# Routing moved to steps 4 to 8, and the column softmax weights turned in blocks by VectorE and moved by sixteen transfers

### What is the reference?

```python
# attention: x (8, 8, 512, 64), state (8, 8, 32, 64), all float32
a  = softmax(scale * x @ state.T)          # over the 32 states
xread = a @ state
a2 = softmax(scale * state @ x.T)          # over the 512 tokens
sread = a2 @ x
t = concat([xread, sread], axis=2)         # 8 blocks of 512 + 32 tokens, 512 wide
# dense layer: w_in (512, 2048), w_out (2048, 512)
h = t @ w_in;  y = maximum(0.01 * h, h) @ w_out
# routed layer: 8 experts, w1 (512, 1024), w2 (1024, 512), top 1
e = argmax(y @ w_gate);  gate = softmax(y @ w_gate)[e];  eom = sigmoid(y @ w_output_gate)[e]
out = gate * eom * (relu(y @ w1[e]) @ w2[e])
```

### What does the change do?

The weights of blocks 1 to 7 are no longer flipped by TensorE. VectorE turns `a2T` in step 9 in blocks of 32 by 32 into `a2_blocks` (in the memory of the `aT_lo` buffer that is next to be written), SyncE moves the blocks in 16 transfers back into `a2T`, and `read_states` takes its weights there. Block 0 keeps the flip. The routing is moved from steps 5 to 14 to steps 4 to 8 (the rows of `route_slots` stay in 14), the last value block is made in step 9 instead of 10, and the clears are issued behind the moves and the `stT` load.

```diff
+        aT_lo_at = cursor[0]
         aT_lo = [at(f"aT_lo{n}", [P, 2, S], f32r) for n in range(2)]
+        a2_blocks = [at(f"a2_blocks{n}", [P, 16, 2, NS], fp32, offset=aT_lo_at + 8 * S * n) for n in range(2)]
         win = at("win", [P, DC, FF1], fp32)
         wout_hi = at("wout_hi", [P, F1, DM], f32r)
...
@@ -261,6 +264,8 @@
         def win_chunk(f):
             return win[:, :, P * f:P * f + P].rearrange("p (i j) n -> p i j n", i=2)
 
+        a2_rows = a2T[:, :, :].rearrange("p g s -> p (g s)").rearrange("p (t c n) -> p t c n", t=4, c=DC)
+
         def blocks_of(r):
...
@@ -309,6 +314,13 @@
                 for k in range(4):
                     sp.dma_start(wg_blocks[NS * k:NS * k + NS, :].rearrange("p (q n) -> p q n", q=4 * DC)[:, :, WG * (k % 2):WG * (k % 2) + WG],
                                  w_gates.rearrange("(q j) n -> j q n", j=NS)).then_inc(wg_blocks_in, 16)
+
+            def move_a2(a):
+                sp.wait_ge(a2_blocks_ready, 2 * a)
+                for c in range(DC):
+                    blocks = a2_blocks[a % 2][NS * c:NS * c + NS].rearrange("p (t q) g n -> p t q (g n)", t=4)
+                    for q in range(DC):
+                        sp.dma_start(a2_rows[NS * q:NS * q + NS, :, c, :], blocks[:, :, q, :]).then_inc(a2_rows_in, 16)
 
             first_xT = xT_in[0:1].rearrange("o c p s -> p (o c) s")
...
@@ -334,14 +346,16 @@
                 if b + 2 < B:
                     sp.wait_ge(scT_ready, b + 2)
                     load_XT(b + 2)
+                move_a2(b + 1)
+                if b + 2 < B:
+                    sp.wait_ge(v_ps, NV * b + NV)
+                    load_stT(b + 2)
+                    if b == 0:
+                        load_wg_blocks()
                     clear_pair(b, 3 * b)
                     clear_pair(b, 3 * b + 1)
-                    sp.wait_ge(v_ps, NV * b + NV)
-                    load_stT(b + 2)
                     sp.wait_ge(sread_ps, b + 2)
                     load_x(b + 2)
-                    if b == 0:
-                        load_wg_blocks()
                     if 3 * b + 2 < PAIRS:
                         clear_pair(b, 3 * b + 2)
...
@@ -565,14 +579,19 @@
                 last.then_inc(a2_ps, 1)
 
             def read_states(a):
-                pe.wait_ge(a2_ready, 2 * a + 2)
+                if a == 0:
+                    pe.wait_ge(a2_ready, 2)
+                    weights = a_flat
+                else:
+                    pe.wait_ge(a2_rows_in, 16 * DC * DC * a)
+                    weights = a2T[:, :, :].rearrange("p g s -> p (g s)")
                 pe.wait_ge(X_in_s, 16 * a + 16)
                 for u in range(2):
                     for t in range(4):
                         for i in range(2):
                             c = 2 * u + i
                             q = 2 * P * t + 2 * NS * c
-                            last = pe.matmul(aux[0][D * i:D * i + D, P * u:P * u + P], a_flat[:, q:q + 2 * NS], X[:, t, P * c:P * c + P],
+                            last = pe.matmul(aux[0][D * i:D * i + D, P * u:P * u + P], weights[:, q:q + 2 * NS], X[:, t, P * c:P * c + P],
                                              start=(t == 0), stop=(t == 3))
                 last.then_inc(sread_ps, 1)
...
@@ -691,19 +710,22 @@
             def beside_down(b, f):
 
                 a, r = b + 1 if b < B - 1 else None, b - 1 if b > 0 else None
-                if f == 3 and r is not None:
-                    if b < B:
-                        pe.wait_ge(v_lo_done, v_count(b, 1, 1))
-                    else:
-                        pe.wait_ge(v_lo_done, v_count(B - 1, NV - 1, 1))
+                if f == 3 and r is not None and b < B:
+                    pe.wait_ge(v_lo_done, v_count(b, 1, 1))
+                    logit_parts(r)
+                elif f == 4 and b == B:
+                    pe.wait_ge(v_lo_done, v_count(B - 1, NV - 1, 1))
                     logit_parts(r)
                 elif f == 5 and r is None:
                     read_states(0)
-                elif f == 4 and r is not None:
+                elif f == 5 and b < B:
+                    ranks(r, 4)
+                elif f == (4 if b < B else 5) and r is not None:
                     flip_parts(r)
                 elif f == 6 and b < B:
                     if r is not None:
                         pe.wait_ge(lg_copied, r + 1)
+                        pe.wait_ge(rank_read, r + 2)
                     else:
                         pe.wait_ge(sread_kept, 1)
                         pe.wait_ge(v_lo_done, v_count(b, 1, 1))
@@ -711,23 +733,19 @@
                 elif f == 7 and a is not None:
                     pe.wait_ge(v_lo_done, v_count(b, 2, 1))
                     scores_T(a)
-                elif f == 10 and b < B:
+                elif f == 9 and b < B:
                     if a is not None:
                         pe.wait_ge(sc_turned, 2 * a)
                         pe.wait_ge(exp2_done, 2 * a + 2)
                     else:
                         pe.wait_ge(v_lo_done, v_count(b, 2, 1))
                     make_v(b, 3)
-                elif f == (11 if b < B else 8) and r is not None:
-                    if b < B:
-                        pe.wait_ge(v_lo_done, v_count(b, 3, 0))
+                elif f == 8 and b == B:
                     ranks(r, 4)
                 elif f == 12 and a is not None:
                     pe.wait_ge(v_lo_done, v_count(b, 3, 1))
                     if r is not None:
                         pe.wait_ge(rank_read, r + 2)
-                    flip_a2(a, 0, aux[0])
-                    flip_a2(a, 1, aux[1])
                 elif f == 13 and a is not None:
                     read_states(a)
...
 
-            def move_sent(r):
+            def move_sent(r, tiles):
                 act.wait_ge(sent_ready, r + 1)
-                for t in range(4):
+                for t in tiles:
                     for k in range(4):
                         last = act.copy(sent_by_tile[NS * k:NS * k + NS, t, :], sent_by_block[NS * t:NS * t + NS, k, :])
-                last.then_inc(sent_moved, 1)
+                last.then_inc(sent_moved, len(tiles))
 
             def exp_gates(r, tiles):
...
@@ -917,10 +935,14 @@
 
             def beside_g(b, f):
                 a, r = b + 1 if b < B - 1 else None, b - 1 if b > 0 else None
-                if r is not None and f == 4:
+                if r is not None and f == (4 if b < B else 5):
                     keep_parts(r)
-                elif a is not None and f in (9, 10):
-                    exp_rows(a, f - 9)
+                elif a is not None and f in (9, 11):
+                    exp_rows(a, f // 2 - 4)
+                elif r is not None and b < B and f == 8:
+                    move_sent(r, (0,))
+                elif b == B and f in (9, 10):
+                    move_sent(r, (2 * f - 18,))
 
             def g_step(b, f):
...
@@ -982,10 +1004,10 @@
                         exp_T(0, 0)
                         exp_T(0, 1)
                     if r is not None:
-                        if f == 7:
+                        if f == (5 if b < B else 7):
                             exp_gates(r, 4)
-                    if b < B and f in (2, 6, 10) and (b, f) != (0, 2):
-                        keep_v(b, (f + 2) // 4)
+                    if b < B and f in (2, 6, 9) and (b, f) != (0, 2):
+                        keep_v(b, (f + 3) // 4)
                     if a is not None:
                         if f == 7:
                             exp_T(a, 0)
@@ -996,8 +1018,10 @@
                             a_hi(a, 1)
                         elif f == 15:
                             keep_v(a, 0)
-                    if r is not None and f == (12 if b < B else 9):
-                        move_sent(r)
+                    if r is not None and b < B and f == 8:
+                        move_sent(r, (1, 2, 3))
+                    elif b == B and f in (9, 10):
+                        move_sent(r, (2 * f - 17,))
                     if b == B - 1 and f == 8:
                         states_hi()
...
@@ -1145,6 +1169,10 @@
             def turn_rows(a, g):
                 dve.wait_ge(a_ready, 2 * a + g + 1)
                 dve.transpose(scT[:, g, :], a_buf[:, g, :]).then_inc(a_turned, 1)
+
+            def turn_a2(a, g):
+                dve.wait_ge(a2T_ready, 2 * a + g + 1)
+                dve.transpose(a2_blocks[a % 2][:, :, g, :], a2T[:, g, :].rearrange("p (k n) -> p k n", n=NS)).then_inc(a2_blocks_ready, 1)
 
             def keep_a2(a, g, of):
...
@@ -1165,6 +1193,8 @@
                 last.then_inc(sread_kept, 1)
 
             def a_lo(a, g):
+                if a > 0 and g == 0:
+                    dve.wait_ge(a2_rows_in, 16 * DC * DC * a)
                 dve.wait_ge(aT_hi_done, 2 * a + g + 1)
                 dve.tensor_tensor(aT_lo[a % 2][:, g, :], scT[:, g, :], aT_hi[a % 2][:, g, :].bitcast(fp32), ALU.subtract).then_inc(aT_lo_done, 1)
...
@@ -1176,11 +1206,9 @@
```

(72 more changed lines are left out.)

### What did one profiled run look like?

One profiled execution on the slowest core, in us unless ns is written; L12 is line 12 of the kernel. 1 busy time (PEld: TensorE's weight loads), 2 busy tenths in 40 slices (PEclk: granted clock), 3 DMA queues, 4 the chain that ended last, 5 costly groups with the idle time before them and its releaser, 6 DMA issues.

```text
span 1108.4 us, 18680 instructions
## 1 busy us (share of the span) xinstructions
PE 1087.0 (98%) x6738; PEld 884.5 (80%) x6739; DVE 649.4 (59%) x1471; ACT 407.0 (37%) x856; POOL 200.9 (18%) x298
## 2 busy tenths in 40 slices
PE   6999999999999999999999999999999999999997
PEld 3777777777777777777777889899988989888895
DVE  7785585765855765857755577654333336376342
ACT  4444343433443533434434555141111124244121
POOL 1000011020020020110200304522222233333331
PEclk9999999999999999999999999999999999999999
DMA  9498396594791992910132101556121123644110
GB/s 341 141 303 238 95 305 180 161 299 120 229 294 56 294 284 78 288 61 1 39 77 76 58 2 58 141 159 181 38 57 47 47 58 77 179 96 138 41 54 25
DMA packets 75124, 150.03 MB, mean 135 GB/s; under 512 B 13343, under 2 KB 14623, under 8 KB 75040
## 3 DMA queue, kind: packets, MB, share of 16 engines
q1 hardware_dynamic: 61808, 115.47, 36.9%
q0 software_dynamic: 13248, 33.71, 10.2%
HBM read 131.24 MB, written 92.01 MB: 201 GB/s over the span
## 4 chain that ended last, share of the span: by engine, by line
PE 89%; DVE 6%; DMA 2%; ACT 2%; issue 1%; DVEq 0%; POOL 0%; SPq 0%; ACTq 0%; POOLq 0%
PE bank L524 28%; PE bank L526 27%; PE bank L525 27%; PE bank L557 3%; PE bank L575 1%; DMA raw<-w_dram 1%; PE bank L596 1%; DVE w_lo L1368 1%; PE bank L535 1%; PE bank L564 1%; DVE gT_lo L1202 0%; DVE g_buf L1192 0%; PE bank L783 0%; ACT w_hi L973 0%; DMA stT<-stT_in_dram 0%
## 5 line engine op out<-in xcount | busy, mean ns | idle before, releaser
L524 PE MATMUL bank<-wout_lo,gT_hi 128*128 128x512 f32 x544 | 213.4, 392 | 0.0
L526 PE MATMUL bank<-wout_hi,gT_hi 128*128 128x512 f32 x544 | 212.0, 390 | 0.0
L525 PE MATMUL bank<-wout_hi,gT_lo 128*128 128x512 f32 x544 | 211.8, 389 | 0.0
L939 ACT CAST gT_hi<-g_buf 128x512 fp32r<-128x512 f32 (+1 forms) x144 | 86.0, 597 | 174.7 <-DVE g_buf L1192 174.7
L1192 DVE TENSOR_TENSOR g_buf<-g_buf,bank 128x512 f32<-128x512 f32 (+1 forms) x144 | 93.8, 652 | 92.3 <-ACT g_buf L931 91.7
L524 PE MATMUL bank<-xgT_lo,w_hi 128*128 128x256 f32 x512 | 144.6, 282 | 0.9 <-DVE w_lo L1368 0.5
L526 PE MATMUL bank<-xgT_hi,w_hi 128*128 128x256 f32 x512 | 143.8, 281 | 0.0
L525 PE MATMUL bank<-xgT_hi,w_lo 128*128 128x256 f32 x512 | 143.8, 281 | 0.0
L1202 DVE TENSOR_TENSOR gT_lo<-g_buf,gT_hi 128x512 fp32r<-128x512 f32 (+1 forms) x144 | 95.1, 661 | 64.9 <-ACT gT_hi L939 63.4
L417 POOL DMA_INDIRECT rows_dram<-y_buf,row_i x34 | 34.4, 1012 | 536.9 <-DVE row_i L1315 516.6
L1029 ACT ACTIVATE hT_hi<-bank 128x256 fp32r<-128x256 f32 x128 | 49.1, 383 | 220.3 <-PE bank L526 220.3
(11 more groups left out here) (221 smaller groups left out, 1731.2 us busy)
## 6 DMA issues: line engine op xcount, KB each, us to landing
rows_dram<-x_in_dram SPq DMA_DIRECT2D x17, 4128.0 KB, 26.7
xq<-rows_dram POOLq DMA_DIRECT2D x88, 128.0 KB, 2.8
raw<-w_dram SPq DMA_DIRECT2D x20, 512.0 KB, 8.6
raw<-w_dram SPq DMA_DIRECT2D x10, 1024.0 KB, 11.3
X<-x_in_dram SPq DMA_DIRECT2D x8, 1024.0 KB, 12.3
XT<-xT_in_dram SPq DMA_DIRECT2D x7, 1024.0 KB, 5.7
win<-w_in_dram SPq DMA_DIRECT2D x4, 1024.0 KB, 12.6
y_buf<-w_out_dram POOLq DMA_DIRECT2D x6, 512.0 KB, 6.3
```

The costliest lines, as they stand in the source:

```text
L524: pe.matmul(o, l_hi, r_lo, start=first, stop=False)
L525: pe.matmul(o, l_lo, r_hi, start=False, stop=False)
L526: return pe.matmul(o, l_hi, r_hi, start=False, stop=last)
L939: act.copy(gT_hi[f % 4][:, 0:w], g_buf[:, n, 0:w]).then_inc(g_hi_done, 1)
```

### How fast was the old version?

| | |
|---|---|
| time, median of 3 runs | 1110.2 us (1109.99 to 1110.3) |
| profiled execution, its own time | 1110.13 us |
| span of the trace | 1108.4 us |
| TensorE busy | 1087.0 us, 98% |
| VectorE busy | 649.4 us, 59% |
| ScalarE busy | 407.0 us, 37% |
| granted TensorE clock, mean | 0.997 of full |
| chain that ended last | TensorE 89%, VectorE 6%, DMA 2%, ScalarE 2% |

### What did the forecast say?

The prediction took TensorE to bound the eight attention and up/down blocks. It subtracted only the removed flips, 7 x 0.87 = 6.1 us, from 1110.2 us to get 1104.1 us, range 1102.3 to 1108.

### Faster or slower?

Change in run time: -0.77%.

The changed kernel takes 1101.32 us (median of 4 runs, 1101.12 to 1102.01) against 1110.25 us before in the same runs: ratio 0.9923, 95% interval 0.9911 to 0.9935, 8.9 us less. The forecast was 1104.1 us with a range of 1102.3 to 1108.0; the direction was right, the time lies 1.0 us under the range.

What follows compares the result with a forecast made beforehand.

Steps and rivals of the forecast that it cites:

- Only what TensorE no longer executes, or a new wait of it, can move the end: In the eight attention and up/down blocks TensorE was taken as the bound, busy 70.00 of 70.00 us in one stretch.
- the rank products and the third value block: Work of TensorE that the change was said only to move, with no gain counted for it.
- The flips: Column softmax weights no longer flipped by TensorE in seven of eight blocks: 0.87 us each, 6.1 us gained in all.
- A few small waits of VectorE on routing: Routing in steps 4 to 8 makes VectorE wait for TensorE and ScalarE; called likelier than slow transfers, worth 1 to 3 us.
- The transfers arrive in time: Sixteen 32 KB transfers before the state read: about 6 us of issuing, some 3 of landing, within about 15 us.
- The feared 29 us of issuing: Strongest way to slower: transfers issued at 1.84 us each, time about 1200 us; little weight, chance of slower overall 0.09.
- its price of 14 us for each block: In the slow-issue case, the state read waits about 14 us more in each of seven blocks.
- the four gate blocks: Small transfers issued in 7.35 us, 1.84 each, behind a clear in a full queue; the model for slow issuing.
- VectorE has idle time in each step: VectorE trades two copies out of a bank for two transposes of the same tile, with idle time in each step.
- two steps of lead: Lead that should hide VectorE's waits in routing steps 4 to 8, up to about 4 us in a step.
- the forecast's chance of slower: Chance 0.09 that the changed kernel is slower, its strongest way being slowly issued small transfers.

### Why was the prediction right in its direction and missed in its size?

The main cause of the 8.9 us is what TensorE no longer executes: the flips of the column softmax weights in seven blocks, 0.91 us each, 6.35 us in all. With the flips put back alone the kernel took 1106.8 us instead of 1101.3. Most of the rest is three waits of TensorE on VectorE that the moved work took away, 2.7 us in the traces. The forecast gave them nothing, and that put the time 1.0 us under its range.

- **Only what TensorE no longer executes, or a new wait of it, can move the end; the rank products and the third value block are "only moved" and worth nothing.** This is the step that failed. The forecast took TensorE for fully busy from one stretch of 70 us in the middle of the blocks and left out the waits that were already there. Outside of that stretch TensorE waited for VectorE three times, 0.8, 0.9 and 1.2 us. With the choice of the first expert put back into step 0 of block 7, the first wait is back (0.83 us in the trace, 0.9 us in the time). With the last pass put back into its old order, the other two are back (2.0 us in the trace, 2.2 in the time). There it was logits asked for in step 3, before the last output block was turned, and sixteen small copies of ScalarE in one step (3.21 us), for which an activation and then VectorE had to wait. The waits view of the whole trace would have shown the three; with their 2.9 us the forecast's own sum gives about 1101.2 us.
- **The flips, forecast as 7 x 0.87 = 6.1 us.** Right: the distance between the two traces changes by 0.91 us at that place in each of seven blocks. The flips put back cost 5.5 us and not 6.35, because 0.1 to 0.4 us of each block come back at the start of step 12 when VectorE has no turns to do. The profile gives 272 ns to one flip, but eight of them lie within 0.79 us, 0.10 us each, as they overlap. The Trainium skill ("TensorE: Matmul & The Clock Gate", Part 4: PE-mode transpose) gives about 275 ns as the duration of a 128x128 one in bf16 within a kernel. The trace agrees on the duration, with 272 ns for float32; what eight in a row cost is the distance of starts, well under half of it.
- **A few small waits of VectorE on routing, worth 1 to 3 us.** What there is is another one: TensorE stops behind VectorE ahead of step 12 in blocks 2 to 6, about 0.3 us each. It is gone when the rows are sent in step 13 instead of 8. That kernel took 1099.5 us against 1101.3; the intervals of the two ratios overlap, but its trace gains 1.4 us in these blocks.
- **The transfers arrive in time.** True, with less margin. Sixteen issues take 10.3 to 11.3 us instead of 6 (about 0.67 each, not 0.37), landing takes 1.9 us instead of 3, and 1.4 to 2.7 us are left instead of some 6. The feared 29 us of issuing did not come (its price of 14 us for each block also left out the landing, which would have made it 17); with the clears behind them even the four gate blocks were issued in 2.10 us instead of 7.35. The Trainium skill ("VectorE: DVE Perf Modes", The three transpose paths) says that VectorE turns blocks of 32 by 32 only. The kernel is built for that: its two turns took 1.30 us, and sixteen transfers then bring the blocks to their partitions. No run here turns the tile on VectorE in another way.
- **VectorE has idle time in each step, and two steps of lead hide the rest.** Not so for the value block. With the new weights, but the last value block in step 10 as before and the row softmax in its old order, the kernel took 1118.4 us, 17 us more than the change and 8.5 us more than before; about 12 us of that are waits of TensorE on the low parts of that block, and about 3 a lower TensorE clock behind two of the waits (granted 0.50 from 305.0 to 308.3 us, for one). The new weights alone, with the routing at its old place too, took 1119.5 us. VectorE is 59% busy, but it works in order. The two turns in step 9 push everything behind them by 1.3 us, and the low parts, on which TensorE started 0.15 us after their end already in the kernel before, stood at the end of that queue. So the forecast's chance of slower was priced at the wrong place, the transfers, for which TensorE waited in none of the runs.

Open: the new weights alone also lost 7.6 us at the starts of blocks 2 to 6, with output copies that waited for row writes (29.6 us on VectorE). Late rows alone do not bring this (1099.5 us). Which of the lateness of the routing (33 us behind the load of `XT` instead of 27) and the clears beside it makes the difference wasn't separated. Nor was it shown why TensorE loses about 1.7 us ahead of step 12 with the routing early and the value block late, and about 1.2 us with both at their old places.

### What carries over to other kernels?

Read the waits of the full engine over the whole trace before saying that moved work is worth nothing: three single waits of about 1 us each were nearly a third of this gain. When an engine off the critical path gets new work, look in its queue for the product that the full engine needs next. Here that product had to be made a step earlier, although the engine was only 59% busy. A change made of parts is not the sum of its parts: here the weights alone cost 9.5 us, the routing alone gave 3.1, and both together 8.9.

### What did the runs show of the hardware?

- Transfers of 32 KB in pieces of 256 bytes within the on-chip memory, sixteen in a row on a free queue, took about 0.67 us each to issue and 1.9 us to land; the 1 MB load of `XT` was issued in 0.37 us. So the issue time did not follow the bytes; what sets it wasn't separated.
- A row write of blocks 1 to 5 that landed in 2.9 to 3.9 us with no clear under way took 8.8 to 11.5 us when the clears (4.1 MB each) were.
- Eight flips of 128x128 in float32 behind one another lay within 0.79 us, at 272 ns for each by the profile.
- In the kernel with the last value block in step 10, TensorE stood for 1.82 to 1.83 us in five blocks. In two of them its granted clock then fell to 0.50, the 1.2 GHz level (305.0 to 308.3 us and 462.0 to 465.3 us), and the block lost 3.3 us instead of 1.7; in the other three it stayed at 1.00.
